# Running all output tiles of a step in one stretch of matmuls in a fused attention and MoE kernel

### What does this kernel compute?

```python
def _attn_ref(q, k, v, w_phi):            # (4, 8, 576, 64), w_phi (64, 128)
    def phi(x):
        proj = np.einsum('bhsd,df->bhsf', x, w_phi)
        proj = proj - np.max(np.abs(proj), axis=-1, keepdims=True)
        return np.concatenate([np.exp(proj), np.exp(-proj)], axis=-1)
    q_p, k_p = (phi(q), phi(k))
    kv = np.einsum('bhsf,bhsd->bhfd', k_p, v)
    z = np.sum(k_p, axis=2)
    num = np.einsum('bhsf,bhfd->bhsd', q_p, kv)
    den = np.einsum('bhsf,bhf->bhs', q_p, z)[..., None] + 1e-06
    return num / den

def _moe_ref(x, w_in, w_out):             # x (2304, 512), w_in (512, 2048), w_out (2048, 512)
    h = x @ w_in
    g = np.where(h > 0.0, h, np.exp(np.minimum(h, 0.0)) - 1.0)
    return g @ w_out

def _moe2_ref(x, w_in, w_out):            # same shapes
    h = x @ w_in
    return (h * np.clip(h + 3.0, 0.0, 6.0) / 6.0) @ w_out
```

### What was edited?

In the loaded steps the down projection no longer stands half after the second and half after the seventh product, but whole after the seventh; in it the 24 wide matmuls (512 columns) come first, then the 24 narrow ones (256). Seven products in a row precede it: fourth and third of one step, then first, second, sixth, fifth and seventh of the next. On ScalarE the first tap moves ahead of the gate, the second and third ahead of the split of the activation; on VectorE `keep_c11` moves ahead of `activate` and `keep_c22` ahead of `g_low`. At a change of block, the splits of operand T3 on VectorE move ahead of `keep_c12`. The fresh steps keep their order. ScalarE's copy of finished output tiles waits for six pieces of the down projection instead of four in a loaded step.

```diff
@@ scalar @@
             def keep_out(x):
 
-                act.wait_ge(down_ok, pieces * ((x + 1) * ff_pairs - 1) + 4)
+                done = 4 if st.fresh((x + 1) * ff_pairs + 1) else 6
+                act.wait_ge(down_ok, pieces * ((x + 1) * ff_pairs - 1) + done)
...
+            def loaded_step(q, x, i, change):
+
+                tap(q, 0)
+                gate(q - 1)
+                tap(q, 1)
+                tap(q, 2)
+                g_split(q - 1)
+                if st.fresh(q + 1):
+                    w_split(q + 1, 1)
+                if change:
+                    xo_split(x + 1, B11)
+                if i == 0:
+                    xo_split(x, B22)
+                if st.fresh(q - 1):
+                    d_split(q - 1)
+                if st.fresh(q + 2):
+                    w_split(q + 2, 0)
+                if change:
+                    xo_split(x + 1, B21)
+                    xo_split(x + 1, T2)
+                    xo_split(x + 1, T1)
+                    xo_split(x + 1, T3)
+                if i == 1:
+                    keep_out(x - 1)
+                keep_c21(q)
+                if change:
+                    xo_split(x + 1, T4)
...
+                if real and not st.fresh(q):
+                    loaded_step(q, x, i, change)
+                    continue
                 gate(q - 1)
@@ vector @@
+            def loaded_step(q, x, i, change):
+
+                keep_c11(q)
+                activate(q - 1)
+                keep_c22(q)
+                g_low(q - 1)
+                if st.fresh(q + 1):
+                    w_low(q + 1, 1)
+                if change:
+                    xo_low(x + 1, B11)
+                if i == 0:
+                    xo_low(x, B22)
+                if st.fresh(q - 1):
+                    d_low(q - 1)
+                if st.fresh(q + 2):
+                    w_sums(q + 2)
+                if i >= ff_pairs - 5 and i < ff_pairs - 1 and x + 1 < LAYERS * n_blocks:
+                    x_sums(x + 1, i - (ff_pairs - 5))
+                if st.fresh(q + 2):
+                    w_low(q + 2, 0)
+                if change:
+                    xo_low(x + 1, B21)
+                    xo_low(x + 1, T2)
+                    xo_low(x + 1, T1)
+                    xo_low(x + 1, T3)
+                if i == 1:
+                    keep_out(x - 1)
+                keep_c12(q)
+                if q < st.per_layer:
+                    clip(q)
+                if change:
+                    xo_low(x + 1, T4)
...
+                if real and not st.fresh(q):
+                    loaded_step(q, x, i, change)
+                    continue
                 activate(q - 1)
@@ tensor @@
-                for k, n in ((of, 0), (of + 1, 1), (of, 1), (of + 1, 0)):
+                down_parts(q, x, i, ((of, 0), (of + 1, 1), (of, 1), (of + 1, 0)))
+
+            def down_all(q):
+
+                x, i = divmod(q, ff_pairs)
+                pe.wait_ge(g_lo_ok, q + 1)
+                if st.fresh(q):
+                    pe.wait_ge(d_lo_ok, st.tile(q) + 1)
+                else:
+                    pe.wait_ge(d_loaded[q % RING], 16 * st.loads(q))
+                if i == 0:
+                    pe.wait_ge(out_act, 2 * x)
+                    pe.wait_ge(out_dve, 2 * x)
+                down_parts(q, x, i, ((0, 0), (1, 1), (2, 0), (3, 1), (0, 1), (1, 0), (2, 1), (3, 0)))
...
                     up_first(q)
                     up_second(q)
-                    down_pair(q - LAG, 0)
+                    if st.fresh(q):
+                        down_pair(q - LAG, 0)
                     up_sixth(q)
                     up_fifth(q)
                     up_seventh(q)
-                    down_pair(q - LAG, 2)
+                    if st.fresh(q):
+                        down_pair(q - LAG, 2)
+                    else:
+                        down_all(q - LAG)
                     up_fourth(q)
                     up_third(q)
```

More of the change, by code:

```diff
@@ L1197, in down_pair, with down_parts @@
                         pe.wait_ge(out_dve, 2 * x)
-                for k, n in ((of, 0), (of + 1, 1), (of, 1), (of + 1, 0)):
+                down_parts(q, x, i, ((of, 0), (of + 1, 1), (of, 1), (of + 1, 0)))
[10 more added lines that the diff above has]
+                down_parts(q, x, i, ((0, 0), (1, 1), (2, 0), (3, 1), (0, 1), (1, 0), (2, 1), (3, 0)))
+            def down_parts(q, x, i, parts):
+                for k, n in parts:
                     cols = slice(k * P, (k + 1) * P)
```

### What did one profiled run look like?

How to read it: one execution, slowest core, us unless ns; L and a number is a source line. 1 busy time by engine, 2 the same in 40 slices (tenths; PEclk the granted TensorE clock), 3 DMA queues, 4 the chain that set the end, 5 groups by cost and what they waited for, 6 DMA issues and landing times.

```text
span 958.1 us, 14654 instructions
## 1 busy us (share of the span) xinstructions
PE 952.9 (99%) x5798; PEld 891.8 (93%) x5798; DVE 561.0 (59%) x580; ACT 453.1 (47%) x617; POOL 92.0 (10%) x68
## 2 busy tenths in 40 slices
PE   9999999999999999999999999999999999999998
PEld 8999999998999999999999999999999999999997
DVE  5888889867787544355535486756644344434232
ACT  5666688765545433234423365454633234333332
POOL 2222287710000000000000000000000000000000
PEclk9999999999999999999999999999999999999999
DMA  6222233382676755363636137575777363655411
GB/s 176 82 82 71 80 82 82 116 319 108 265 269 243 294 232 213 150 231 132 242 132 252 68 143 280 221 278 211 295 286 286 142 236 133 236 199 230 165 45 66
DMA packets 45891, 176.57 MB, mean 184 GB/s; under 512 B 23440, under 2 KB 23824, under 8 KB 33552
## 3 DMA queue, kind: packets, MB, share of 16 engines
q1 hardware_dynamic: 45696, 175.65, 49.6%
q10 hardware_dynamic: 144, 0.20, 0.1%
HBM read 124.98 MB, written 50.86 MB: 184 GB/s over the span
## 4 chain that ended last, share of the span: by engine, by line
PE 99%; DMA 0%; ACT 0%; DVE 0%; issue 0%; ACTq 0%
PE out_ps L1204 42%; PE up_ps L1177 37%; PE qn_ps L1146 6%; PE kv_ps L1119 6%; PE proj_ps L1054 5%; PE qn_ps L1135 2%; PE kv_ps L1122 1%; DMA x_sum<-w_phi 0%; PE kv_ps L1103 0%; PE proj_ps L1085 0%; DVE row_max L782 0%; DVE u L785 0%; ACT k_phi L532 0%; ACT w_bd_hi L675 0%; ACT xT L647 0%
## 5 line engine op out<-in xcount | busy, mean ns | idle before, releaser
L1204 PE MATMUL out_ps<-g_hi,d_ring 128*128 128x512 f32 (+1 forms) x1536 | 378.2, 336 | 0.0
L1177 PE MATMUL up_ps<-xo_hi,w_ring 128*128 128x384 f32 x1344 | 358.6, 335 | 0.0
L1204 PEld LDWEIGHTS out_ps<-g_hi,d_ring 128*128 128x128 f32 x1536 | 268.5, 189 | 30.3 <-DVE g_lo L920 0.4
L1204 PE MATMUL out_ps<-g_lo,d_ring 128*128 128x512 f32 (+1 forms) x768 | 257.9, 336 | 0.0
L1177 PEld LDWEIGHTS up_ps<-xo_hi,w_ring 128*128 128x128 f32 x1344 | 245.0, 188 | 1.7 <-issue 1.2
L1177 PE MATMUL up_ps<-xo_lo,w_ring 128*128 128x384 f32 x672 | 225.1, 335 | 0.0
L1204 PEld LDWEIGHTS out_ps<-g_lo,d_ring 128*128 128x128 f32 x768 | 145.4, 189 | 15.3
L629 ACT ACTIVATE taps<-up_ps 128x384 f32<-128x384 f32 x144 | 69.9, 485 | 119.5 <-PE up_ps L1177 119.5
L1177 PEld LDWEIGHTS up_ps<-xo_lo,w_ring 128*128 128x128 f32 x672 | 126.2, 188 | 0.1
L947 DVE TENSOR_TENSOR h_up<-taps,up_ps 128x384 f32<-128x384 f32 x48 | 26.6, 554 | 163.8 <-PE up_ps L1177 163.8
L920 DVE TENSOR_TENSOR g_lo<-t_up,g_hi 128x1536 fp32r<-128x1536 f32 x48 | 84.4, 1758 | 51.0 <-ACT g_hi L622 51.0
(11 more groups left out here) (99 smaller groups left out, 942.6 us busy)
## 6 DMA issues: line engine op xcount, KB each, us to landing
w_ring<-up_split SPq DMA_DIRECT2D x32, 1792.0 KB, 7.8
d_ring<-down_split SPq DMA_DIRECT2D x32, 1024.0 KB, 9.5
up_split<-w_ring SPq DMA_DIRECT2D x16, 1792.0 KB, 6.7
down_split<-d_ring SPq DMA_DIRECT2D x16, 1024.0 KB, 8.9
qk_raw<-qk SPq DMA_DIRECT2D x32, 320.0 KB, 3.0
w_raw<-w_up SPq DMA_DIRECT2D x16, 512.0 KB, 9.1
d_raw<-w_down SPq DMA_DIRECT2D x16, 512.0 KB, 6.8
v_ones<-v SPq DMA_DIRECT2D x16, 320.0 KB, 3.6
```

The source lines that it names most:

```text
L1177: last = nc.tensor.matmul(up_ps[:, bank, 0:HALF], w_ring[:, q % RING, s, cols], o[:, b, k, :], start=(first and m == 0), stop=(m == 5), sk ...
L1204: last = nc.tensor.matmul(out_ps[:, at:at + piece.stop - piece.start], d_ring[:, q % RING, s, r, cols], g[:, q % 2, r, piece], start=(i == ...
```

### What were the times without the change?

| what | value |
| --- | --- |
| median of 3 runs | 960.47 us |
| profiled execution | 959.96 us, span 958.1 us |
| granted TensorE clock, mean | 0.999 of full speed |
| TensorE busy | 952.9 us (99%) |
| VectorE busy | 561.0 us (59%) |
| ScalarE busy | 453.1 us (47%) |
| chain that ended last | TensorE 99%, of it down matmuls 42%, up matmuls 37% of the span |
| up copies on ScalarE (`tap`) | 144 of 485 ns |
| adds on VectorE (`keep_c12`) | 48 of 554 ns |
| DMA issue to landing | up weights 7.8 us, down weights 9.5 us |

### What happened to the run time?

Run time stayed within half a per cent, up by 0.36%.

The changed kernel takes 964.11 us (median of 7, 963.81 to 964.55) against 960.47 us before: ratio 1.0036, 95% interval 1.0027 to 1.0045. It is slower by 3.6 us.

The account below looks back on a forecast made before the run. The prediction took TensorE to bound the loaded steps (99% of the chain of waits). Losses at block changes and the first layer's end, 1.2, 0.25, 0.1 and 1.1 us, sum to 2.65 us: 963.1 us, range 960.9 to 965.3.

Parts of the forecast that it names:

- Nothing to win on TensorE: TensorE in loaded steps: no matmul removed, no gap between wide and narrow ones, so reordering them saves nothing.
- The splits at a change of block: VectorE's splits of T3 and T4 ahead of an add that TensorE waits for: 2.65 us lost in sum.
- first loaded step of the first layer: First sum on VectorE there starts at about 3.5 us where 2.3 is wanted: 1.2 us lost.
- next block: Next change of block, with the split of T4 alone ahead of the add: 0.25 us lost.
- second layer's first loaded step: Change of block at the second layer's first loaded step, without the clip: 0.1 us lost.
- last step of the first layer: VectorE, full up to its add: one more split and a later activation split, less the moved sum, lose 1.1 us.
- Ordinary loaded steps: Loaded steps outside the changes of block: the new reads of the banks fit within one product, with no loss.
- the tap behind the gate: ScalarE, ordinary loaded step: sixth product ready to be read at about 3.3 us, gate done at 3.24, so it fits.
- The high side of the forecast: A tap late by 0.1 us in each loaded step would add 3.2 us.

### Why was the prediction right on direction and size, with one step of it wrong?

**Main cause.** The change moved the time from 960.47 to 964.11 us because VectorE's adds that read the two PSUM banks end later than TensorE, now without down matmuls between its products, wants the banks, and TensorE waits. About half, 1.97 us by the distances of successive steps, comes from splits of the next block's operands (T3 and T4) that stand ahead of such an add at three of the 48 steps (with only these splits put behind the sums, 961.72 us). The other half, 2.1 us, comes from the first sum of each of the 32 loaded steps, which ends about 0.1 us late (with only that sum cut to half its columns, and so from 0.55 to 0.35 us, 961.72 us as well). The kernel before took 960.13 us beside these two. With both edits in one kernel, it took 960.07 us beside 959.94 for the kernel before.

**Nothing to win on TensorE: right.** The forecast said that a loaded step repeats every 15.60 us without gaps between matmuls, so that a new order of them saves nothing. With both late reads cured and the long stretch kept, steps took 15.60 us again. With wide and narrow matmuls alternating again, they took 15.68 instead of 15.66.

**The splits at a change of block: right in kind, too high in sum.** The forecast had 2.65 us; these steps lost 1.97. Term by term, forecast and measured: first loaded step of the first layer 1.2 and 1.06, next block 0.25 and 0.22, second layer's first loaded step 0.1 and nothing, last step of the first layer 1.1 and 0.69 over its neighbours. The last was mis-sized because I took the split of the activation to start 0.7 us later, as it does in an ordinary step. In that step it was late already before the change: 6.81 us after the add of the step before, as VectorE's timeline before the change shows,

```profile
547.83 0.55 DVE L947 TENSOR_TENSOR h_up<-taps,up_ps 128x384 f32<-128x384 f32 x1 [3.96 <-PE up_ps L1177]
...
554.64 1.76 DVE L920 TENSOR_TENSOR g_lo<-t_up,g_hi 128x1536 fp32r<-128x1536 f32 x1 [1.42 <-ACT g_hi L622]
```

and 7.16 after it,

```profile
550.47 0.55 DVE L979 TENSOR_TENSOR h_up<-taps,up_ps 128x384 f32<-128x384 f32 x1 [3.80 <-PE up_ps L1245]
...
557.63 1.76 DVE L952 TENSOR_TENSOR g_lo<-t_up,g_hi 128x1536 fp32r<-128x1536 f32 x1 [0.82 <-ACT g_hi L622]
```

so 0.35 later. With 0.87 for one more split and 0.47 less for the moved sum that is 0.75 us, which is what the step grew by (15.90 to 16.65).

**Ordinary loaded steps: wrong.** A loaded step outside the changes of block was forecast to take the new reads at no loss. They cost 0.065 us in each of 32 steps, 2.1 us, half of the result. I had looked at the tap behind the gate, ScalarE's second copy behind the activation function, as the read with the longest work in front of it. That one did fit. The high side of the forecast had a tap late by 0.1 us in each loaded step, for 3.2 us: a loss of this kind, but of another read and at a price too high. The one that did not fit was the first sum (`keep_c11`), with VectorE idle in front of it: I took it to behave as the last add of a step, which TensorE outruns just as closely without a loss. But the last add waits for one semaphore and starts 0.20 us after its product; the first sum waits for three and starts 0.3 us after its own, and its 0.55 us then end too late for the weight load of the fifth product. Before the change over 4 us of down matmuls stood between its product and the next use of the bank, so its own delay was never to be seen. Without one of its three waits the loss fell to 0.03 us a step (963.24 us). What the step from one wait to two costs was not isolated. In the Trainium skill, "Perfetto Trace Analysis", section "Identifying Dependency Chains", it is said that an instruction that waits for several engines may have semaphore instructions put in ahead of it for the further conditions. The trace agrees: a semaphore instruction stands at the waits of this sum, with a median of 50 ns for three waits and of 21 ns in the kernel with one wait less, where the sum starts 0.03 us sooner after the add (2.15 against 2.18 us).

The two errors, 0.7 too much and 2.1 too little, partly cancelled: 963.1 us forecast, 964.11 measured. So it was in part luck that the number came so near. (Together they make 1.4 us, and the two times lie only 1.0 apart: the step distances hold a loss of 4.0 us, which fits the 960.13 us of the kernel before in the later runs, and the forecast started from 960.47.)

### What carries over to other kernels?

Where products share a small number of PSUM banks, the slack of a read is the length of the one product between it and the next use, less its own duration, less the time from the product's end to its start, and less the time by which the next user's weight load has to be free ahead of its matmul. Here that is 1.04 us less 0.55, less 0.20 for the last add or 0.30 for the first sum, less 0.1 from the end of the read to the weight load, less 0.17 by which loads run ahead. It leaves about 0.02 us for the last add and some -0.08 for the first sum. So every read has to be measured by its own start and not by a sibling's, and whatever fills the same queue only now and then (splits at a change of block) belongs behind it. A loss below 0.1 us per step showed in no list of waits here, only in the summed idle time of the weight loads (1.7 us before, 6.3 after). To find its places, take the distance between equal instructions of successive steps before and after, which located all of this one.

### What did the runs show of the hardware that I had not expected?

- An add on VectorE with one wait started 0.20 us after the next product had begun (503.26 to 503.46 us in the trace of the changed kernel). The sum two products, 2.08 us, later started 2.15 us after that add with two waits and 2.18 us with three, so 0.07 and 0.10 us later than its sibling. Only the step from three waits to two was isolated. The semaphore instruction at these waits took 50 ns at the median with three and 21 ns with two.
- A weight load of TensorE started 0.1 us after the end of the add that it waited for (506.23 to 506.34), and a weight load 0.10 us late made the next matmuls only some 0.04 to 0.06 us late, since loads run ahead of their matmul by up to 0.17 us.
- The first wide matmuls after narrow ones took 0.02 us more for a pair (0.47 against 0.45 us) where the two kinds alternate inside the long stretch. The tail of the kernel before, where nothing but down matmuls is left, has it too, with 0.47 us from 942.01 to 942.48:

```profile
942.01 0.63 PE L1204 MATMUL out_ps<-g_hi,d_ring 128*128 128x512 f32 x2
942.48 0.39 PE L1204 MATMUL out_ps<-g_lo,d_ring 128*128 128x512 f32 x1
```
